# Late weight pieces of a fused attention and MLP kernel: a wait on the normalising multiply, and the rounded part on ScalarE

**Trace summary.** How to read it: one execution, slowest core, us unless ns; L and a number is a source line. 1 busy time by engine, 2 the same in 40 slices (tenths; PEclk the granted TensorE clock), 3 DMA queues, 4 the chain that set the end, 5 groups by cost and what they waited for, 6 DMA issues and landing times.

```text
span 1110.1 us, 16457 instructions
## 1 busy us (share of the span) xinstructions
PE 1080.5 (97%) x6292; PEld 888.2 (80%) x6292; DVE 722.4 (65%) x995; ACT 585.0 (53%) x968; POOL 175.2 (16%) x136
## 2 busy tenths in 40 slices
PE   7998998989999999999999999999999999999998
PEld 6877776768888888888888888888888888888886
DVE  4169998999999999999999998822112121211211
ACT  4456777567767777866866777612212131221311
POOL 4024562431122112012122100100000000000000
PEclk9999999999999999999999999999999999999999
DMA  9779994101211211211210143320102010020001
GB/s 301 199 167 238 269 258 124 48 20 38 76 40 41 94 42 47 85 57 47 81 61 28 57 151 116 133 95 6 71 0 76 0 38 38 0 76 0 38 1 39
DMA packets 123038, 91.37 MB, mean 82 GB/s; under 512 B 89596, under 2 KB 105980, under 8 KB 119804
## 3 DMA queue, kind: packets, MB, share of 16 engines
q1 hardware_dynamic: 120124, 85.68, 25.9%
q10 hardware_dynamic: 2880, 5.24, 1.3%
HBM read 62.59 MB, written 28.31 MB: 82 GB/s over the span
## 4 chain that ended last, share of the span: by engine, by line
PE 52%; DVE 37%; issue 7%; ACT 3%; DMA 1%; ACTq 0%; SPq 0%; DVEq 0%
PE banks L1295 24%; PE banks L1311 11%; DVE nr L1184 7%; DVE nr L1181 6%; DVE nr L1188 5%; PE banks L1279 5%; DVE sq L1164 4%; DVE g_lo L1193 4%; PE banks L227 4%; PE banks L726 4%; DVE poly L1171 4%; PE banks L745 1%; DVE probs L638 1%; DVE neg_max L629 1%; DVE poly L1174 1%
## 5 line engine op out<-in xcount | busy, mean ns | idle before, releaser
L1279 PE MATMUL banks<-g_hi,weights 128*128 128x512 f32 x768 | 252.5, 391 | 5.9 <-DVE g_lo L1193 5.9
L227 PE MATMUL banks<-x_hi,weights 128*128 128x512 f32 x768 | 251.6, 390 | 0.0
L1295 PE MATMUL banks<-x_hi,weights 128*128 128x512 f32 x768 | 244.3, 389 | 0.0
L1225 DVE TENSOR_TENSOR nr<-habs,banks 128x512 f32<-128x512 f32 x48 | 33.0, 688 | 250.7 <-ACT habs L1107 250.7
L1279 PEld LDWEIGHTS banks<-g_hi,weights 128*128 128x128 f32 x768 | 144.2, 188 | 40.2 <-DVE g_lo L1193 10.0
L1295 PEld LDWEIGHTS banks<-x_hi,weights 128*128 128x128 f32 x768 | 144.1, 188 | 30.0
L227 PEld LDWEIGHTS banks<-x_hi,weights 128*128 128x128 f32 x768 | 144.1, 188 | 29.9
L1107 ACT ACTIVATE habs<-banks 128x512 f32<-128x512 f32 x48 | 28.6, 595 | 239.1 <-PE banks L1295 239.1
L1279 PE MATMUL banks<-g_lo,weights 128*128 128x512 f32 x384 | 149.5, 389 | 0.0
L227 PE MATMUL banks<-x_lo,weights 128*128 128x512 f32 x384 | 149.4, 389 | 0.0
L1295 PE MATMUL banks<-x_lo,weights 128*128 128x512 f32 x384 | 149.4, 389 | 0.0
(11 more groups left out here) (85 smaller groups left out, 1549.9 us busy)
## 6 DMA issues: line engine op xcount, KB each, us to landing
x_raw<-x_transposed_dram SPq DMA_DIRECT2D x11, 1024.0 KB, 4.8
second_mlp_weights_dram<-split SPq DMA_DIRECT2D x16, 512.0 KB, 3.0
weights<-second_mlp_weights_dram SPq DMA_DIRECT2D x8, 1024.0 KB, 5.0
v_sb<-in_v SPq DMA_DIRECT2D x44, 160.0 KB
qk_sb<-in_q SPq DMA_DIRECT2D x24, 256.0 KB, 4.3
x_transposed_dram<-y_sb SPq DMA_DIRECT2D x6, 1024.0 KB, 4.5
x_transposed_dram<-xt_sb ACTq DMA_DIRECT2D x20, 256.0 KB, 3.4
out<-y_sb SPq DMA_DIRECT2D x5, 1024.0 KB, 4.2
```

Of the source, the lines that this page charges most:

```text
L227: last = nc.tensor.matmul(to[:, :], slot[:, m, a, cols], x[:, c, :], start=c == 0 and n == 0, stop=c == KC - 1 and n == 2)
L1279: last = nc.tensor.matmul(bank[4 + c][:, :], slot[:, m, a, cols], g[:, m % G_BUFS, :], start=m == 0 and n == 0, stop=m == SLOTS - 1 and n ...
L1295: last = nc.tensor.matmul(bank[2 * (j % 2) + w][:, :], bslot[:, j, 2 + 2 * w + a, cols], x[:, c, :], start=c == 0 and n == 0, stop=c == KC ...
```

**Old kernel.**

| what | value |
|---|---|
| three runs | 1111.99, 1114.20, 1114.22 us (median 1114.2) |
| profiled execution | span 1110.1 us, from its first instruction to its last; its own time isn't listed apart from the three runs |
| TensorE, VectorE, ScalarE, GpSimd busy | 1080.5, 722.4, 585.0, 175.2 us |
| chain that ended last | TensorE 52%, VectorE 37%, issue 7%, ScalarE 3% |
| 40 slices, VectorE | 8 to 9 tenths busy from 83 us to about 610 us |
| normalising multiply, L658, 24 of them | 33.0 us, 1374 ns mean; the shortest 0.96 us |
| small addition on the sums, L654, 24 of them | 9.6 us, 398 ns mean; the shortest 0.15 us |
| weight pieces on GpSimd | hi (L193) 1.04 us at least, lo (L196) 1.27 us at least |
| step of VectorE in the first block of g | 6.57 us while pieces run (205.22 to 211.80), 4.76 us after (250.16 to 254.92) |

**Task.**

```python
scores = scale * np.matmul(q_c, k_full.transpose(0, 1, 3, 2))   # chunks of 32 queries
a = softmax(scores);  out = np.matmul(a, v_full)                 # x: 3072 tokens x 512
h = x @ w_in                                                     # 512 -> 2048
P = a[0] + a[1]*h + a[2]*h**2 + a[3]*h**3
Q = 1.0 + np.abs(b[0])*np.abs(h) + np.abs(b[1])*h**2
x = (P / (Q + 1e-06)) @ w_out                                    # 2048 -> 512
a = x @ w1;  b = x @ w2;  y = ((a * b) @ w3) @ w_out2
```

**Change tried.** Each of the 20 pieces of the attention part also waits until the normalising multiply of the tile with its number is done. The 8 late pieces are shared: ScalarE copies the raw piece to its rounded part at the end of its step, and GpSimd does only the subtraction, once ScalarE is done and VectorE has finished g of the next step. For this, ScalarE's first block is written out ahead of its loop.

```diff
+    def parts(self, weights, m, w):
+
+        return [weights[:, (4 * m + a) * BLK:(4 * m + a + 1) * BLK] for a in (2 * w, 2 * w + 1)]
+
     def split_weights(self, pool, weights, ones, n, count, m, w):
 
-        hi, lo = [weights[:, (4 * m + a) * BLK:(4 * m + a + 1) * BLK] for a in (2 * w, 2 * w + 1)]
+        hi, lo = self.parts(weights, m, w)
         pool.wait_ge(self.raw_loaded[w], count * 16)
...
             m, w = sh.late(t)
+            pool.wait_ge(normalised, t + 1)
             sh.split_weights(pool, weights, ones, 2 * EARLY + t, EARLY + t // 2 + 1, m, w)
...
         pool.wait_ge(x_lo_dve, 2)
-        for t in range(LATE, LATE + REST):
-            m, w = sh.late(t)
-            pool.wait_ge(g_lo_ready, t - LATE + 1)
-            sh.split_weights(pool, weights, ones, 2 * EARLY + t, EARLY + t // 2 + 1, m, w)
+        for n in range(REST):
+            m, w = sh.late(LATE + n)
+            hi, lo = sh.parts(weights, m, w)
+            pool.wait_ge(rest_hi_ready, n + 1)
+            pool.wait_ge(g_ready, n + 2)
+            pool.tensor_tensor(out=lo, in0=sh.raw[:, w, :], in1=f32(hi), op=ALU.subtract).then_inc(sh.raw_split, 1)
...
+        def rest_hi(n):
+
+            m, w = sh.late(LATE + n)
+            act.wait_ge(sh.raw_loaded[w], (EARLY + (LATE + n) // 2 + 1) * 16)
+            nc.scalar.activation(sh.parts(weights, m, w)[0], sh.raw[:, w, :], ACT.Copy).then_inc(rest_hi_ready, 1)
...
         step(0, 0)
         tail.copy_xT(B - 1, TPB - 1)
+        rest_hi(0)
         step(0, 1)
         tail.store_x(B - 1, TPB - 1)
-        with act.Fori(0, NBLK - 1) as i:
+        rest_hi(1)
+        for m in range(2, SLOTS):
+            step(0, m)
+            if m < REST:
+                rest_hi(m)
+        step(1, 0, y_before=0)
+        step(1, 1)
+        with act.Fori(1, NBLK - 1) as i:
             for m in range(2, SLOTS):
                 step(i, m)
```

More of the change, by code:

```diff
@@ L880, in mlps @@
     w_out_done, y_done = sem("w_out_done"), sem("y_done")
+    rest_hi_ready = sem("rest_hi_ready")
     y_act, y_dve, y_stored = sem("y_act"), sem("y_dve"), sem("y_stored")
```

**Outcome.** New time over old: 0.9938, so faster.

The changed kernel took 1106.33 us (median of 4 runs, 1105.79 to 1108.35) against 1114.21 us (4 runs, 1111.99 to 1114.83). The ratio is 0.9938 with a 95% interval of 0.9925 to 0.9951, which is 5.5 to 8.4 us of gain. The profiled execution took 1108.35 us with a span of 1106.6 us; it is the slowest of the four, so the two spans differ by only 3.5 us.

What follows compares the result with a forecast made beforehand. TensorE was taken as held back by VectorE's 6.57 us step in the first block of g, and saturated afterwards. 1114.2 - 7 (g part) - 0.5 (attention wait) = 1106.7 us, range 1102 to 1111.

Steps and rivals of the forecast that it cites:

- The mechanism: First block of g: two GpSimd operations per late piece stretch two VectorE ones, 1.8 us per piece, and TensorE feels it.
- the g part: First block of g: sharing the eight late pieces removes most of the GpSimd overlap; gain 5.6 to 7.6 us, say 7.
- the wait in attention: Attention part: the new wait is nearly empty, only the second piece really waits, most stretch stays; 0.5 us of gain.
- deficit of matmul records: TensorE, 191.0 to 244.4 us: 3.80 matmuls per us against 4.43 when saturated; 34 matmuls missing, 7.6 us.
- The plain idle time: TensorE, 191.0 to 244.4 us: busy for 47.81 of 53.40 us, so 5.6 us idle, the gain's lower figure.
- VectorE's step falls below TensorE's need: First block of g: VectorE's step goes from 6.57 us to 4.8 to 5.0, below TensorE's about 5.4.
- ScalarE absorbs its copy: First block of g: one 0.6 us copy more per step fits in ScalarE's waits of 0.62 and 0.28 us.
- The gain carries to the end: After the first block of g TensorE is saturated to the end, so the 5.6 to 7.6 us gain carries through.
- The feared opposite: Attention: shifted pieces lock onto the multiplies, 10 us more, about 1117 us; slower was given a chance of 0.04.

**Why the prediction was right.**

Predicted were 1106.7 us, in a range of 1102 to 1111, and a gain; measured were 1106.33 us. The mechanism was right. That the sum came within 0.4 us is partly luck: the term of the g part was about 1 us too small, and the 0.5 us put on the wait in attention, of which no run shows anything clear of the noise, made up for some of it.

**The main cause** is the time that VectorE lost beside GpSimd in the first block of g. Eight times GpSimd's two operations on a weight piece stretched two VectorE operations from 0.69 us each to 1.53 and 1.67. VectorE's step was 6.57 us where TensorE needs 5.44, and TensorE waited. The change takes this away: from its first product of g to its sixteenth TensorE took 94.83 us before and 87.04 after, and from attention's last normalising multiply to the end it was 925.8 us before and 917.7 after. It was shown by putting it back: with an idle pair of GpSimd operations at the old place in VectorE's step, whose results nothing in that block waited for, the stretches were 1.52 and 1.66 us again, the products of g took 94.23 us, the part to the end 925.7 us, and the kernel 1112.48 us.

**The size of the g part.** The prediction put 5.6 to 7.6 us on it and took 7, from TensorE's idle time and its deficit of matmul records in the trace of before. TensorE lost 7.8 us in that block, and the profiles differ by 8.1 to the end, a little above the range. The deficit of matmuls, 7.6, was nearly right; it misses the last 0.2 us, since its window ends before the last late step. The plain idle time, 5.6, was no fair lower bound: matmuls overlap in the records, so that a wait of 0.84 us stands for a loss of 1.14, and splitting the difference at 7 made this term 0.8 to 1.1 us too small. The other 0.3 us lie in the later blocks, where single profiles of the same code differ by up to 1 us. VectorE's own saving, 1.81 x 8 = 14.5 us, is no measure of the gain: beyond the step that TensorE needs it turned into VectorE's waits.

**VectorE's step falls below TensorE's need.** It did: 4.77 us, then 5.44, paced by TensorE. Each half of the change alone would not have done it. With both parts still on GpSimd but released at the new moment the step was 5.82 us and the kernel took 1107.88; with the rounded part on ScalarE but the remainder released at the old place in VectorE's step it was 5.87 and the kernel took 1107.58. TensorE lost 1.6 and 1.4 us in the block then, and by their times to the end about 2 us of the gain were left behind.

**ScalarE absorbs its copy.** It did: the copy takes 0.64 us, and ScalarE still waits 0.51 us for VectorE before g's rounded part.

**The gain carries to the end.** It did: TensorE is busy for all of the 74.00 us from 270 to 344 in both kernels, and from its sixteenth product of g to the end it took 822.2 us before and 822.0 after.

**The wait in attention is nearly empty.** Each of the 20 weight pieces of the attention part had to wait for its tile's normalising multiply. The prediction gave this 0.5 us and expected most of the stretch to stay, which is the time by which GpSimd lengthens VectorE's normalising multiplies (10 us in all) and, not counted in the prediction, the small additions before them. Together the stretch went from 15.7 to 15.0 us; alone, the wait gave a ratio of 0.9997 (0.9986 to 1.0008), and without it the rest of the change took 1105.15 us. The wait is fulfilled before nearly every piece's data have landed: it held one of the 20 pieces, for 1.3 us. The feared opposite, pieces that lock onto the multiplies for 10 us more, didn't come. What the prediction left out is that this stretch costs little anyway. With the wait on the next tile's multiply 11 us of it went away, and the kernel took 1107.67 us, no faster than the change as it is. The loads run at a DMA share of 1.04 to 1.09 from 110 to 140 us in all these profiles. TensorE waits for v in all but that of the kernel before, 1.5 to 4.4 us in all; that the loads are what holds attention is the likely reading, but no run changed the loads, so it stays open.

**The Trainium skill** agrees with the mechanism. Its page "SBUF — State Buffer", section "Who interferes with whom", says that a VectorE instruction with two inputs in SBUF contends with a GpSimd instruction that reads SBUF, that the shared ports are an exclusive lock, with the order of issue deciding who blocks, and that an instruction with at most one SBUF input doesn't contend, outside the two-port modes, which a `tensor_scalar` can enter when its operands allow. Here a remainder of two SBUF inputs that began 0.10 us after a GpSimd operation of 1.29 us ended 0.55 us after it, at 1.74 us instead of 0.69; products with one input in PSUM took 0.68 and 0.75 us beside GpSimd, as alone.

**What to carry to other kernels.**

Put GpSimd's operations beside those VectorE operations that read PSUM or reduce, release them by the instruction just before that stretch, and keep them shorter than it: 1.30 us fitted beside 1.4 us of PSUM products at no cost, 2.4 us didn't. Price such a collision by what the saturated engine's step lacks (6.57 less 5.44 us), not by the stretched engine's loss, and only for the steps in which the saturated engine really waits: with a step of 5.82 us eight times 0.38 would be 3.0 us, and TensorE lost 1.6, as VectorE was ahead at first. Don't take the idle time in the records for the loss where matmuls overlap. Before adding a wait, look whether what it holds isn't already later: a wait that is fulfilled on arrival orders nothing.

**What the runs showed of the hardware that was not expected.**

A very small VectorE operation waits as long as a large one. The addition on 128x8 elements takes 0.15 us alone; in the kernel after it took 1.26 us beside GpSimd's L200, which ran from 83.14 to 84.41 us. VectorE's timeline:

```profile
81.21 0.94 DVE L650 TENSOR_REDUCE sums<-probs 128x8 f32<-128x768 f32 x1
...
83.18 1.26 DVE L659 TENSOR_SCALAR rsums<-sums 128x8 f32<-128x8 f32 x1
```

It has one SBUF input, so this isn't the case of two inputs; it ends with GpSimd's operation. So do all 14 of these additions that took over 0.2 us in this profile: each ends 0.02 to 0.03 us after an operation of GpSimd. No run here shows by which way they contend. The reductions, L629 and L645 before, keep 0.94 to 0.96 us wherever GpSimd runs.

A late load of v can cost attention twice. In the profile of the changed kernel TensorE waited 2.83 us for it and then ran at a granted clock of 0.50, that is 1.2 GHz, where it had 1.00, 2.4 GHz, before the wait. Windows of the kernel after, and then its timeline:

```profile
150.00:152.40 2.40, 2.27 (x44) 1.55 (x41) 2.04 (x5) 1.46 (x3) 2.27 (x3) 1.00 1.03 271
152.40:155.20 2.80, 0.00 (x0) 0.00 (x1) 2.65 (x3) 1.34 (x2) 0.00 (x0) 0.78 0.98 247
155.20:160.00 4.80, 4.80 (x47) 4.61 (x48) 0.13 (x1) 2.00 (x4) 3.74 (x4) 0.50 0.90 205
```

```profile
155.20 1.98 PE L791 MATMUL banks<-pT,v_sb 96*64 96x64 f32 x32 [2.83 <-DMA v_sb<-in_v]
...
162.25 1.15 PE L791 MATMUL banks<-pT,v_sb 96*64 96x64 f32 x32
```

The same 32 matmuls take 1.98 us there and 1.15 us seven us later, and the tile took 8.8 us from multiply to multiply. The profile without the wait on the multiply has such a tile too (9.4 us: v came 2.52 us late, and the 32 matmuls took 1.97 us), so it is not that wait's doing. Not every late load does it: in the kernel with the wait on the next tile's multiply v came 1.62 us late once, and the 32 matmuls behind it took 1.15 us.
